# Reordering one reciprocal and one product, and moving eight subtractions from VectorE to GpSimd, in an attention and two-mixer kernel

## The chip, the cores and the metric

The kernel runs on one core of a Trainium2 chip. The metric is device microseconds (us) for one execution. Of the kernel before, three timed runs stand: 431.26, 432.77 and 432.91 us, with the median at 432.77.

## The reference

The inputs are q, k and v of 2 batches × 8 heads × 768 rows × 64. Three layers follow one another. Everything is float32.

```
scores = q @ k^T / sqrt(64), kept where the key is among the first 4 or within the last 128; softmax; @ v
x      = heads side by side: 2 x 768 x 512

theta  = x @ w_theta
zr, zi = x * cos(theta), x * sin(theta)
u      = x + w_tok_r @ zr + w_tok_i @ zi          (products over the 768 tokens)
x      = u + relu(u @ w_ch)

h      = relu(x @ w_in);  u, v = halves of h
v      = layer norm of v (mean, variance, 1e-6)
out    = (u * (w_spatial @ v + b_spatial)) @ w_out
```

## The kernel before

Matrix products of full accuracy are made of three: each operand is split into a high part (rounded to the format of the product) and a rest, the "low" part, that is the operand minus its high part. `product` (L1137 to L1141) issues low × high, high × low and high × high into one bank. So each product waits for a rest somewhere. The names end in `_hi` or `h` and `_lo` or `l`.

**Attention.** The 16 heads are taken in pairs: 4 pairs × 2 batches × 6 row tiles make 48 matrices m. TensorE, VectorE and ScalarE each run `group(g)` for g up to 23, with two matrices in each, and four matrices (two groups) form a unit u. On TensorE a group is: scores of matrices 2g and 2g+1, times v of 2g−4 and 2g−3, transposes of the probabilities of 2g−2 and 2g−1, and then in even groups the turn of four output tiles (`turn_o`), in odd ones the turn of the normalised tiles of x (`turn_x`). `scores(m)` waits for the exponentials of m−2, since there are two banks of scores. On VectorE a group is, for each of the two matrices, a masked fold of the scores (L867) and two row maxima (L873); then in odd groups `normalise` (L900), which multiplies the turned output by the reciprocals of the sums; then the two `diagonal` products (L880), which wait for the transposes; and at the end of an even group `weights` (L894), the reciprocal of four tiles' sums, 128x8. On ScalarE a group is the exponentials of 2g, in even groups `total` (L603), which writes the sums into `den`, the exponentials of 2g+1, and the copies of the turned probabilities (L582), which wait for the diagonals. There is one `den` and one `rden`: `total(u)` waits for the reciprocal of unit u−1 (`s_rden`), and `weights(u)` for the normalisation of unit u−1.

The heads' inputs are split on GpSimd (`split_pair`, five instructions for each head pair of a batch), which also makes `v_d`, splits w_theta in between (`split_theta`, L479 and L481) and, behind all that, the first six tiles of the token weights (`split_tok`).

**Theta.** x lies transposed in `x_t`. `theta(t)` for the 12 row tiles multiplies it by w_theta: 12 matmuls a tile. It waits for the rest of its tile, `xtl`. ScalarE makes the high part (`x_high`, L575), VectorE the rest (`x_low`, L886). The tiles 0 to 3 lie in the end of the attention stage; the tiles 4 to 11 come behind a branch. There VectorE works by pairs of tiles k: `x_low` of tiles 2k+4 and 2k+5, then `reduce(k)`, four steps on each of the two tiles that bring the angle into the range of the sine (L1006, L1009, L1012, L1016; the first and the last are tensor_scalar from SBUF to SBUF). ScalarE rounds the turns (`rounded`) before and makes the cosines behind (`cosines(k)`: L687 and L690).

**Token products.** There are 16 turns: cosine or sine, batch, and column tile of 128. For each turn VectorE multiplies x by the cosine (`z_product`, L1028), ScalarE makes the high part (`z_high`, L702) and GpSimd the rest (`z_low`, L510); TensorE's `token_block(turn)` waits for the rest and writes bank `turn % 2`, and `add_y` adds the bank to `x_t`. Turn 0 needs the cosines of tiles 0 to 5, so of the pairs 0 to 2. Theta's pairs lie in the banks 0, 1, 2, 0, 3, 2 (`theta_ps`), the pair 3 in bank 0.

The order on each engine is written out by hand; there is no planner. The layers behind (w_ch, w_in, the spatial product and w_out) are not touched by the change.

## Time and profile before

| | |
|---|---|
| median of three timed runs | 432.77 us |
| the profiled execution | 431.02 us |
| its span | 429.2 us |
| TensorE matmul busy | 407.1 us, 95% |
| VectorE busy | 207.4 us, 48% |
| ScalarE busy | 172.3 us, 40% |
| GpSimd busy | 188.4 us, 44% |

The profile is one execution. The span runs from its first to its last instruction; the profiled execution's own time lies a little above it. In the rows, PE is TensorE, PEld its weight loads, DVE is VectorE, ACT ScalarE, POOL GpSimd. L and a number is the line in the kernel. A bracket behind a row says how long the engine was idle before it and what the trace puts down as the end of that; "xN" says that N instructions are merged in the row, and its time is then from the first one's start to the last one's end. Matmuls overlap, so that the times of neighbouring rows of TensorE can't be added; the distances of their starts can.

### The profile page before, as it was taken

The page shows a single profiled execution, that of the slowest core. Times are in us where ns is not written, and L with a number is a line of the kernel's source. Part 1 is how long each engine was busy: PE and PEld are TensorE (multiplying, and loading weights), DVE is VectorE, ACT ScalarE, POOL GpSimd, SP SyncE. Part 2 cuts the span into 40 slices and gives each one's busy share as a digit, 9 for nine tenths or more (in the row PEclk, how much of TensorE's full clock was granted, in tenths as well). Part 3 has the DMA queues.
Part 4 walks back from the last instruction along what each step waited for, and adds up shares of the span by engine and source line. Part 5 has one row for each costly group of instructions (what it writes and reads, how often), then busy time and mean ns, then how long its engine had stood idle before and what let it go on. Part 6 is the DMA issues. An engine that isn't in the chain of part 4 may idle for free.

```text
span 429.2 us, 6948 instructions
## 1 busy us (share of the span) xinstructions
PE 407.1 (95%) x2616; PEld 359.9 (84%) x2616; DVE 207.4 (48%) x432; ACT 172.3 (40%) x440; POOL 188.4 (44%) x135
## 2 busy tenths in 40 slices
PE   3998998998999899999999999999999999999996
PEld 2777777777878799999999978878888799999885
DVE  5676676777199943313326466156154213224221
ACT  4667767767288533313330044134223301101220
POOL 4948878995000788767635000000000474342442
PEclk9999999999999999999999999999999999999999
DMA  8566544210000300050000240000002000000222
GB/s 247 209 218 234 167 150 152 77 36 2 4 2 2 98 2 0 2 195 2 0 2 0 82 176 0 2 0 1 0 5 92 0 2 2 0 0 0 98 99 98
DMA packets 9986, 26.35 MB, mean 61 GB/s; under 512 B 1248, under 2 KB 2528, under 8 KB 9952
## 3 DMA queue, kind: packets, MB, share of 16 engines
q1 hardware_dynamic: 8592, 21.71, 14.5%
q0 software_dynamic: 1072, 4.19, 3.0%
q8 instruction: 20, 0.33, 0.3%
q14 instruction: 14, 0.11, 0.1%
q10 hardware_dynamic: 288, 0.00, 0.0%
HBM read 22.76 MB, written 3.15 MB: 60 GB/s over the span
## 4 chain that ended last, share of the span: by engine, by line
PE 84%; DVE 8%; ACT 4%; issue 2%; DMA 1%; POOL 0%; SPq 0%; ACTq 0%
PE ps L1139 22%; PE ps L1141 22%; PE ps L1140 22%; PE ps L1194 7%; PE ps L1161 5%; PE ps L1171 3%; ACT probs L569 2%; PE ps L1209 1%; DVE ps L1009 1%; DVE sin_sb L1012 1%; DVE xtl L886 1%; DMA k_raw<-in_k_t 1%; PE ps L1173 1%; DVE p_d L880 1%; DVE cos_sb L1006 1%
## 5 line engine op out<-in xcount | busy, mean ns | idle before, releaser
L1139 PE MATMUL ps<-tok_hi,zl 128*128 128x384 f32 x192 | 64.2, 335 | 1.7 <-POOL zl L510 1.7
L1140 PE MATMUL ps<-tok_lo,zh 128*128 128x384 f32 x192 | 64.1, 334 | 0.0
L1141 PE MATMUL ps<-tok_hi,zh 128*128 128x384 f32 x192 | 64.1, 334 | 0.0
L1034 DVE TENSOR_TENSOR x_t<-ps,x_t 128x768 f32<-128x768 f32 x16 | 15.3, 957 | 58.6 <-PE ps L1141 58.5
L569 ACT ACTIVATE probs<-ps,neg_max 128x132 f32<-128x132 f32 (+1 forms) x96 | 35.3, 383 | 10.1 <-DVE neg_max L873 9.4
L510 POOL TENSOR_TENSOR zl<-cos_sb,zh 128x768 fp32r<-128x768 f32 x8 | 19.4, 2429 | 44.0 <-ACT zh L702 44.0
L542 POOL DMA_DIRECT2D wo_raw<-in_moe_w_out x1 | 0.8, 791 | 86.0 <-PE ps L1141 86.0
L1139 PEld LDWEIGHTS ps<-tok_hi,zl 128*128 128x128 f32 x192 | 36.0, 188 | 2.1 <-POOL zl L510 2.1
L1140 PEld LDWEIGHTS ps<-tok_lo,zh 128*128 128x128 f32 x192 | 36.0, 188 | 0.0
L1141 PEld LDWEIGHTS ps<-tok_hi,zh 128*128 128x128 f32 x192 | 36.0, 188 | 0.0
L537 POOL TENSOR_TENSOR vl<-vn_sb,vh 128x768 fp32r<-128x768 f32 x8 | 19.6, 2447 | 37.2 <-ACT vh L752 37.2
L1139 PE MATMUL ps<-sp_hi,vl 128*128 128x384 f32 x96 | 32.2, 335 | 0.7 <-ACT gate_t L779 0.7
L1140 PE MATMUL ps<-sp_lo,vh 128*128 128x384 f32 x96 | 32.1, 334 | 0.0
L1141 PE MATMUL ps<-sp_hi,vh 128*128 128x384 f32 x96 | 32.1, 334 | 0.0
L1161 PE MATMUL ps<-k_hi,q_lo 64*128 64x260 f32 (+1 forms) x96 | 18.3, 374 | 13.9 <-ACT probs L569 8.1
L510 POOL TENSOR_TENSOR zl<-sin_sb,zh 128x768 fp32r<-128x768 f32 x8 | 20.8, 2604 | 20.6 <-ACT zh L702 20.6
L1117 DVE TENSOR_TENSOR mixed<-ps,b_row 128x768 f32<-128x768 f32 x8 | 7.7, 958 | 43.1 <-PE ps L1141 43.1
L1161 PEld LDWEIGHTS ps<-k_hi,q_lo 64*128 64x128 f32 x96 | 10.0, 197 | 20.5 <-issue 18.3
L557 POOL TENSOR_TENSOR gl<-gate_t,gh 128x512 fp32r<-128x512 f32 x12 | 15.4, 1287 | 23.1 <-ACT gh L801 23.1
L873 DVE TENSOR_REDUCE neg_max<-ps 128x1 f32<-128x132 f32 (+1 forms) x96 | 23.7, 289 | 1.7
L867 DVE COPY_PREDICATED ps<-tri_r,ps 128x256 f32<-128x256 int32 (+1 forms) x40 | 17.1, 428 | 14.9 <-PE ps L1161 14.8
L760 ACT ACTIVATE x2h<-x 128x512 fp32r<-128x512 f32 x12 | 7.6, 632 | 39.5 <-DVE x L1057 39.5
(141 smaller groups left out, 1103.1 us busy)
## 6 DMA issues: line engine op xcount, KB each, us to landing
tok_raw<-in_w_tok SPq DMA_DIRECT2D x6, 768.0 KB, 6.3
v_raw<-in_v_p SPq DMA_DIRECT2D x8, 384.0 KB, 3.0
out<-o_sb SPq DMA_DIRECT2D x12, 256.0 KB, 2.0
k_raw<-in_k_t SPq DMA_DIRECT2D x7, 394.0 KB, 5.0
q_raw<-in_q_t SPq DMA_DIRECT2D x7, 384.0 KB, 4.2
sp_raw<-in_w_sp SPq DMA_DIRECT2D x3, 768.0 KB, 6.3
in_raw<-in_moe_w_in POOLq DMA_DIRECT2D x1, 2048.0 KB, 8.2
th_raw<-in_moe_w_theta SPq DMA_DIRECT2D x1, 1024.0 KB, 8.9
```

The lines of the kernel that those rows point to most:

```text
L510: pool.tensor_tensor(zl[turn % 2][:, :, :], trig[c][:, b * TILES:(b + 1) * TILES, n * P:(n + 1) * P], zh[turn % 2][:, :, :].bitcast(F32), ...
L537: pool.tensor_tensor(vl[b][:, :, :], vn_sb[:, b * TILES:(b + 1) * TILES, bass.ds(n * P, P)], vh[b][:, :, :].bitcast(F32), ALU.subtract).th ...
L557: pool.tensor_tensor(gl[b][:, :, :], gate_t[:, :, bass.ds((2 * n + b) * P, P)], gh[b][:, :, :].bitcast(F32), ALU.subtract).then_inc(s_gl[b ...
L569: act.activation(probs[m % 4][:, cols, h], s_ps[m % 2][:, h, cols], ACT.Exp, bias=neg_max[:, m % 2, h:h + 1], accum_out=sums[:, m % GT, h: ...
L867: dve.copy_predicated(s_ps[m % 2][:, :, cols], mask[:, cols].bitcast(I32).unsqueeze(1).broadcast_to([P, 2, width]), s_ps[m % 2][:, :, sour ...
L873: dve.tensor_reduce(neg_max[:, m % 2, h:h + 1], s_ps[m % 2][:, h, cols], AX.X, ALU.max, negate=True).then_inc(s_max, 1)
L1034: dve.tensor_tensor(x_t[part].rearrange("p o (h t) -> p (o h) t", h=2), banks[turn % 2][:, :, 0:HALFSEQ], x_t[part].rearrange("p o (h t) - ...
L1139: pe.matmul(dst, w_lo, m_hi, start=first, stop=False)
L1140: pe.matmul(dst, w_hi, m_lo, start=False, stop=False)
L1141: return pe.matmul(dst, w_hi, m_hi, start=False, stop=last)
L1161: mm = pe.matmul(s_ps[m % 2][:, h, 0:keys.stop - keys.start], q_part[rows, tile], k_part[rows, keys], start=(part == 0), stop=(part == 2))
L1194: mm = pe.matmul(o_ps[rows, cols], values[:, rows], turned[h], start=(j == 0), stop=(j == len(parts) - 1))
```

## The change

Four edits.

- On VectorE, `weights(u)` moves from the end of the even group 2u+4 to the odd group 2u+3, behind `normalise` and ahead of the diagonals. With that the call of `weights(UNITS - 2)` behind the groups goes too, as the last group has it.
- The rests of x for theta's tiles 4 to 11 go from VectorE to GpSimd, in a new function `x_rest`. There they stand behind the token weights' splits and ahead of the first `z_low` and of the load of w_ch.
- `z_product(0)` moves on VectorE ahead of `reduce(3)`, and on ScalarE `z_high(0)`, with a wait for an iota that is long made, moves ahead of `rounded` of tiles 8 and 9 and `cosines(3)`.
- Since turn 0 of the token products may now start while the theta pair 3 is still in bank 0, the turns take the banks the other way round: `banks[(turn + 1) % 2]`, in `token_block` and in `add_y`.

```diff
--- before.py
+++ after.py
@@ -517,6 +517,14 @@
                 pool.wait_ge(s_ch_w, 2 * piece + 1)
                 pool.tensor_tensor(ch_lo[part], ch_raw[part], ch_hi[part].bitcast(F32), ALU.subtract).then_inc(s_ch_w, 1)
 
+            def x_rest(t):
+
+                pool.wait_ge(s_xth[t % 2], t // 2 + 1)
+                pool.tensor_tensor(xtl[x_set(t)][:, :, :], x_t[:, :, t * P:(t + 1) * P], xth[x_set(t)][:, :, :].bitcast(F32),
+                                   ALU.subtract).then_inc(s_xtl[t % 2], 1)
+
+            for t in range(4, GT):
+                x_rest(t)
             z_low(0)
             for b in range(2):
                 pool.wait_ge(s_theta[b], GT // 2)
@@ -711,11 +719,11 @@
                     rounded(2 * k + b)
                 if k >= 1:
                     cosines(k - 1)
+            act.wait_ge(s_g_iota, 1)
+            z_high(0)
             for b in range(2):
                 rounded(2 * (HALVES + 1) + b)
             cosines(HALVES)
-            act.wait_ge(s_g_iota, 1)
-            z_high(0)
             for b in range(2):
                 act.wait_ge(s_theta[b], HALVES + 2)
             z_high(1)
@@ -905,12 +913,12 @@
 
                 for m in (2 * g, 2 * g + 1):
                     maxima(m)
-                if g % 2 == 1 and g >= 5:
-                    normalise((g - 5) // 2)
+                if g % 2 == 1:
+                    if g >= 5:
+                        normalise((g - 5) // 2)
+                    weights((g - 3) // 2)
                 for m in (2 * g - 2, 2 * g - 1):
                     diagonal(m)
-                if g % 2 == 0 and g >= 4:
-                    weights((g - 4) // 2)
 
             first_low_q(0)
             first_low_k()
@@ -927,7 +935,6 @@
             by_general = dve.value_load(general[0:1, 0:1])
             for g in range(GROUPS - 2, GROUPS):
                 group(g)
-            weights(UNITS - 2)
             for t in range(2):
                 x_low(t)
             for m in (ALL - 2, ALL - 1):
@@ -1032,7 +1039,7 @@
                 dve.wait_ge(s_zused, turn + 1)
                 part = (slice(None), slice(n, n + 1), slice(b * SEQ, (b + 1) * SEQ))
                 dve.tensor_tensor(x_t[part].rearrange("p o (h t) -> p (o h) t", h=2),
-                                  banks[turn % 2][:, :, 0:HALFSEQ],
+                                  banks[(turn + 1) % 2][:, :, 0:HALFSEQ],
                                   x_t[part].rearrange("p o (h t) -> p (o h) t", h=2), ALU.add).then_inc(s_u, 1)
 
 
@@ -1080,14 +1087,11 @@
                                       rstd[:, t:t + 1], ALU.subtract, ALU.mult).then_inc(s_vn, 1)
 
             for k in range(TILES):
-                if k < TILES - 2:
-                    for b in range(2):
-                        x_low(2 * k + 4 + b)
+                if k == HALVES:
+                    z_product(0)
                 reduce(k)
                 if k >= HALVES:
-                    z_product(k - HALVES if k == HALVES else k - HALVES + 1)
-                if k == HALVES:
-                    z_product(1)
+                    z_product(k - HALVES + 1)
 
             def input_low(c):
                 dve.wait_ge(s_in_hi, c + 1)
@@ -1320,7 +1324,7 @@
                         pe.wait_ge(s_wlo, c * TILES + s + 1)
                     for g in range(2):
                         cols = slice(g * HALFSEQ, (g + 1) * HALFSEQ)
-                        mm = product(banks[turn % 2][:, g, 0:HALFSEQ], zh[turn % 2][:, s, :], zl[turn % 2][:, s, :],
+                        mm = product(banks[(turn + 1) % 2][:, g, 0:HALFSEQ], zh[turn % 2][:, s, :], zl[turn % 2][:, s, :],
                                      tok_hi[:, c * TILES + s, cols], tok_lo[:, c * TILES + s, cols], s == 0,
                                      s == TILES - 1)
                 mm.then_inc(s_zused, 1)
```

VectorE in the attention stage, before: an odd group's end (from `x_sb`, the normalisation) and the even group behind it. `ps` are the scores or the turned probabilities in PSUM, `p_d` the diagonal products, `rden` the reciprocals.

```order
L900 TENSOR_TENSOR x_sb<-ps,rden 128x4x128
L880 TENSOR_TENSOR p_d_90<-ps,tri_c 128x256
L880 TENSOR_TENSOR p_d_91<-ps,tri_c 128x256
L867 COPY_PREDICATED ps<-unseen,ps 128x2x128
L873 TENSOR_REDUCE neg_max<-ps 128x1 x2
L867 COPY_PREDICATED ps<-tri_r,ps 128x2x132
L873 TENSOR_REDUCE neg_max<-ps 128x1 x2
L880 TENSOR_TENSOR p_d_90<-ps,tri_c 128x256
L880 TENSOR_TENSOR p_d_91<-ps,tri_c 128x256
L894 RECIPROCAL rden<-den 128x8
```

And now:

```order
L908 TENSOR_TENSOR x_sb<-ps,rden 128x4x128
L902 RECIPROCAL rden<-den 128x8
L888 TENSOR_TENSOR p_d_90<-ps,tri_c 128x256
L888 TENSOR_TENSOR p_d_91<-ps,tri_c 128x256
L875 COPY_PREDICATED ps<-unseen,ps 128x2x128
L881 TENSOR_REDUCE neg_max<-ps 128x1 x2
L875 COPY_PREDICATED ps<-tri_r,ps 128x2x132
L881 TENSOR_REDUCE neg_max<-ps 128x1 x2
L888 TENSOR_TENSOR p_d_90<-ps,tri_c 128x256
L888 TENSOR_TENSOR p_d_91<-ps,tri_c 128x256
```

The reciprocal has gone from behind the even group's two diagonals to the place between the odd group's normalisation and its diagonals. What ends the even group is a diagonal.

VectorE at the end of theta, before: the rests of tiles 10 and 11 (`xtl`), the four steps of pair 3, and two cosine products (`cos_sb<-x_sb,cos_sb`).

```order
L886 TENSOR_TENSOR xtl_132<-x_t,xth_128 128x512
L886 TENSOR_TENSOR xtl_133<-x_t,xth_129 128x512
L1006 TENSOR_SCALAR cos_sb<-cos_sb 128x512 x2
L1009 TENSOR_TENSOR ps<-ps,cos_sb 128x512 x2
L1012 SCALAR_TENSOR_TENSOR sin_sb<-cos_sb,ps 128x512 x2
L1016 TENSOR_SCALAR sin_sb<-sin_sb 128x512 x2
L1028 TENSOR_TENSOR cos_sb<-x_sb,cos_sb 128x6x128 x2
L1006 TENSOR_SCALAR cos_sb<-cos_sb 128x512 x2
```

And now, from the last steps of pair 2 on:

```order
L1019 SCALAR_TENSOR_TENSOR sin_sb<-cos_sb,ps 128x512 x2
L1023 TENSOR_SCALAR sin_sb<-sin_sb 128x512 x2
L1035 TENSOR_TENSOR cos_sb<-x_sb,cos_sb 128x6x128
L1013 TENSOR_SCALAR cos_sb<-cos_sb 128x512 x2
L1016 TENSOR_TENSOR ps<-ps,cos_sb 128x512 x2
L1019 SCALAR_TENSOR_TENSOR sin_sb<-cos_sb,ps 128x512 x2
L1023 TENSOR_SCALAR sin_sb<-sin_sb 128x512 x2
L1035 TENSOR_TENSOR cos_sb<-x_sb,cos_sb 128x6x128
L1013 TENSOR_SCALAR cos_sb<-cos_sb 128x512 x2
```

The rests are gone, and the first cosine product stands ahead of pair 3's steps; the second one has stayed behind them.

GpSimd behind the last split of the first six token weight tiles, before (`zl` are the rests of z, `ch_raw` is the load of w_ch):

```order
L467 TENSOR_TENSOR tok_lo<-tok_raw,tok_hi 128x768
L510 TENSOR_TENSOR zl_140<-cos_sb,zh_138 128x768
L523 DMA ch_raw<-in_moe_w_ch 128x4x512
L510 TENSOR_TENSOR zl_141<-cos_sb,zh_139 128x768
```

And now:

```order
L467 TENSOR_TENSOR tok_lo<-tok_raw,tok_hi 128x768
L523 TENSOR_TENSOR xtl_130<-x_t,xth_126 128x512
L523 TENSOR_TENSOR xtl_131<-x_t,xth_127 128x512
L523 TENSOR_TENSOR xtl_132<-x_t,xth_128 128x512
L523 TENSOR_TENSOR xtl_133<-x_t,xth_129 128x512
L523 TENSOR_TENSOR xtl_130<-x_t,xth_126 128x512
L523 TENSOR_TENSOR xtl_131<-x_t,xth_127 128x512
L523 TENSOR_TENSOR xtl_132<-x_t,xth_128 128x512
L523 TENSOR_TENSOR xtl_133<-x_t,xth_129 128x512
L510 TENSOR_TENSOR zl_140<-cos_sb,zh_138 128x768
L531 DMA ch_raw<-in_moe_w_ch 128x4x512
L510 TENSOR_TENSOR zl_141<-cos_sb,zh_139 128x768
```

Eight rests of x of 128x512 have come in between, two for each pair of tiles, into four buffers in turn.

## Rows read from the trace of the kernel before

**Rows 1.** Busy time by engine in one stretch: us, engines (instructions), PEclk, DMA.

```profile
24.00:97.00 73.00, 66.11 (x782) 55.19 (x780) 51.10 (x158) 51.97 (x207) 57.52 (x48) 1.00 0.46 152
```

**Rows 2.** The waits: engine, line, waited for: us in total, times, longest.

```profile
ACT den L603 <- DVE rden L894: 15.6, 10, 1.9
...
PE ps L1161 <- ACT probs L569: 8.1, 11, 0.8
```

**Rows 3.** Timeline: start, us, engine, line, work, xcount, [idle before, releaser].

```profile
81.12 0.21 ACT L603 ACTIVATE den<-sums 128x8 f32<-128x8 f32 x1 [1.87 <-DVE rden L894]
...
82.17 0.39 PE L1161 MATMUL ps<-k_hi,q_lo 64*128 64x260 f32 x2 [0.83 <-ACT probs L569]
```

**Rows 4.** Timeline of TensorE: first scores of five groups, and one turn of x.

```profile
72.78 0.39 PE L1161 MATMUL ps<-k_hi,q_lo 64*128 64x260 f32 x2
...
77.04 0.33 PE L1161 MATMUL ps<-k_hi,q_lo 64*128 64x128 f32 x2
...
80.71 0.39 PE L1161 MATMUL ps<-k_hi,q_lo 64*128 64x260 f32 x2
...
84.89 0.60 PE L1209 MATMUL ps<-ident,x_sb 128*128 128x128 f32 x4
85.42 0.39 PE L1161 MATMUL ps<-k_hi,q_lo 64*128 64x260 f32 x2
...
88.68 0.33 PE L1161 MATMUL ps<-k_hi,q_lo 64*128 64x128 f32 x2
```

**Rows 5.** Timeline of VectorE: folds and maxima of one group, normalisation of another.

```profile
86.11 0.43 DVE L867 COPY_PREDICATED ps<-tri_r,ps 128x256 f32<-128x256 int32 x1 [0.59 <-PE ps L1161]
...
87.44 0.50 DVE L873 TENSOR_REDUCE neg_max<-ps 128x1 f32<-128x132 f32 x2
...
99.85 0.68 DVE L900 TENSOR_TENSOR x_sb<-ps,rden 128x512 f32<-128x512 f32 x1
```

**Rows 6.** Timeline of TensorE behind the last group.

```profile
101.75 0.44 PE L1194 MATMUL ps<-p_t,v_raw 128*64 128x128 f32 x4 [0.46 <-ACT p_t L582]
```

**Rows 7.** Timeline of GpSimd: last step of the fourth pair's split.

```profile
35.83 1.83 POOL L460 TENSOR_TENSOR q_lo<-q_raw,q_hi 128x768 fp32r<-128x768 f32 x1
```

**Rows 8.** Timeline of TensorE: that pair's first scores.

```profile
40.42 0.33 PE L1161 MATMUL ps<-k_hi,q_lo 64*128 64x128 f32 x2
```

**Rows 9.** Timeline of TensorE: theta's tile 4, and the first token product.

```profile
118.92 0.47 PE L1139 MATMUL ps<-th_hi,xtl 128*128 128x512 f32 x1 [0.35 <-issue]
...
142.66 0.44 PE L1139 MATMUL ps<-tok_hi,zl 128*128 128x384 f32 x1 [1.69 <-POOL zl L510]
```

**Rows 10.** Timeline of VectorE: two rests, the fourth theta pair, what follows.

```profile
132.88 1.28 DVE L886 TENSOR_TENSOR xtl<-x_t,xth 128x512 fp32r<-128x512 f32 x2
134.09 0.75 DVE L1006 TENSOR_SCALAR cos_sb<-cos_sb 128x512 f32<-128x512 f32 x2
...
137.82 1.81 DVE L1028 TENSOR_TENSOR cos_sb<-x_sb,cos_sb 128x768 f32<-128x768 f32 x2
```

**Rows 11.** Timeline of ScalarE: last step of the third pair's cosines, first high parts.

```profile
133.81 1.33 ACT L690 ACTIVATE cos_sb<-cos_sb,half_pi 128x512 f32<-128x512 f32 x2
...
139.88 1.56 ACT L702 ACTIVATE zh<-cos_sb 128x768 fp32r<-128x768 f32 x2
```

**Rows 12.** GpSimd's rests of a 128x512 piece: duration ns min/median/max.

```profile
L481 POOL TENSOR_TENSOR th_lo<-th_raw,th_hi x4: 1280/1282/1287, 41.8 to 77.0; 128x512 fp32r<-128x512 f32 x4
```

**Rows 13.** Timeline of GpSimd: the first two low parts of z.

```profile
140.79 1.82 POOL L510 TENSOR_TENSOR zl<-cos_sb,zh 128x768 fp32r<-128x768 f32 x1 [38.19 <-ACT zh L702]
...
143.73 2.88 POOL L510 TENSOR_TENSOR zl<-cos_sb,zh 128x768 fp32r<-128x768 f32 x1
```

**Rows 14.** Busy time by engine in a stretch of the token products (columns of Rows 1).

```profile
150.00:200.00 50.00, 50.00 (x291) 50.00 (x290) 16.30 (x18) 16.32 (x27) 37.91 (x23) 1.00 0.12 43
```

**Rows 15.** Timeline of VectorE and GpSimd in one place.

```profile
147.22 2.43 DVE L1016 TENSOR_SCALAR sin_sb<-sin_sb 128x512 f32<-128x512 f32 x2
...
147.47 1.90 POOL L467 TENSOR_TENSOR tok_lo<-tok_raw,tok_hi 128x768 fp32r<-128x768 f32 x1
```

## The prediction

> **What bounds the kernel now.** I read the waits first, then the timeline where they stand, then the stretches. From 24 to 97 us the attention stage runs, and TensorE, the engine that is busy longest, is so for 66.11 of 73.00 us at full granted clock [rows 1]: some 7 us are open there, and most have one name. The list of waits has ScalarE's `den` waiting for VectorE's reciprocal 15.6 us in 10 places, and TensorE's scores waiting for ScalarE's exponentials 8.1 us in 11 [rows 2]. Rows 3 show how the two hang together: ScalarE has stood still 1.87 us for VectorE's reciprocal, which stands behind both diagonals, and runs `den` at 81.12, in the middle of its group, with the second matrix's exponentials queued behind; TensorE needs those before the scores two matrices on, and starts them at 82.17 after 0.83 us idle [rows 3]. That repeats in every group of odd number from 5 to 23, ten times; the eleventh wait of the list is group 3's, ahead of the first `den` that waits.
>
> The second place is the passage from theta to the token products. Theta's last product ends and the first token product starts at 142.66 after 1.69 us idle for `zl` [rows 9]. From theta's tile 4 at 118.92 to the end at 142.66 − 1.69 = 140.97 TensorE does eight tiles, 2.76 us each, without a gap: this stage is TensorE's, and only its end and its beginning can be won or lost.
>
> **The change, part by part.**
>
> *The reciprocal.* It goes from the end of an even group to the odd group ahead of it, behind `normalise` and before the diagonals. `den` is then known a whole group early, so all ten waits of `den` go. What a stall costs is more than the idle share of it: a full group with a stall runs 85.42 − 80.71 = 4.71 us and one without 80.71 − 77.04 = 3.67; a short one (it holds a first tile, which has fewer products) 77.04 − 72.78 = 4.26 with and 88.68 − 85.42 = 3.26 without [rows 4]. That is 1.04 and 1.00 us.
>
> Not all of it comes back, since in odd groups the turn of x waits for `normalise`, and that for VectorE's two folds and maxima. Without a stall these start 86.11 − 85.42 = 0.69 us into the group and end at 87.44 + 0.50, 2.52 in; `normalise` adds 0.68 [rows 4, 5], and the turn starts at 3.2. From a turn to the next group are 85.42 − 84.89 = 0.53 us [rows 4], so no odd group is shorter than 3.73. A full one gains 4.71 − 3.73 = 0.98, a short one 4.26 − 3.73 = 0.53. Of the ten, groups 7, 9, 13, 15, 19 and 21 are full and 5, 11 and 17 short: 6 × 0.98 + 3 × 0.53 = 7.5 us. Group 23 has no scores behind it. There TensorE waits for the copied probabilities until 101.75 [rows 6], behind `normalise`, which starts at 99.85 [rows 5], and two diagonals; VectorE is nearly in one piece there, so I count 0.2 us. The reciprocal itself, eight values a partition and so shorter than the smallest reduction (two take 0.50 [rows 5]), now lies ahead of the diagonals; the copies behind them are wanted only after the next group's scores, which hide it, except in group 23, where it is in the 0.2. Sum: 7.7 us; from below 4.3 if a wait of VectorE halves each (ten times 0.43), from above 9 × 1.03 + 0.4 = 9.7.
>
> *The rests to GpSimd.* Eight rests of 128x512 leave VectorE, where two take 134.09 − 132.88 = 1.21 us [rows 10], and cost 1.28 each on GpSimd by the same kind of piece [rows 12]. GpSimd has nothing else there: it waits 38.19 us for the first `zh` [rows 13]. In its queue they stand behind the token weights' splits, which are over long before, and ahead of the first low part of z and the load of w_ch; that load waits for the end of theta anyway. The first rest gates theta's tile 4 and comes 1.28 − 0.61 = 0.67 us later. The row has TensorE there at 118.92, with its last 0.35 us put down to issue and not to the rest [rows 9], so the cost is between 0 and 0.67; I take 0.15. The later ones have 2.76 us of product each as cover.
>
> *The cosine product ahead of the fourth pair, and its high part on ScalarE.* In VectorE's row the fourth pair's steps run from 134.09 to 137.82 and the product behind them [rows 10]; the third pair's cosines, all it needs, are ready at 133.81 + 1.33 = 135.14 [rows 11]. Now: product 135.2 to 136.1 (half of 1.81), high part 0.78 (half of 1.56), low part 1.82 [rows 10, 11, 13], with hand-overs 139.0. TensorE comes at 140.97 + 0.15 = 141.1. So the 1.69 us go, with 2.1 us in hand; the rests' contention below eats most of it. The token product's bank changes place with its partner because the fourth pair still lies in the first one; that costs nothing. What is late next is the second token product: its low part hangs behind the fourth pair's steps, which now end 137.82 + 1.3 = 139.1 at best, then cosines, high and low part: before, it was begun 143.73 − 137.82 = 5.9 us behind the steps and took 2.88 [rows 10, 13], now done at 139.1 + 5.9 + 2.9 = 147.9 at worst. A token product is 36 matmuls, and 291 run in 50.00 us [rows 14]: 6.19 us, so it is wanted at 141.1 + 6.2 = 147.3. In those 5.9 us ScalarE also made the first high part (0.78) and GpSimd the first low part, which now come earlier; I leave 0.1 us for it.
>
> *Contention.* At 147.22 two clamps of VectorE, which take 0.75 us elsewhere, took 2.43, with a subtraction of GpSimd beside them from 147.47 for 1.90; and GpSimd's `zl` at 143.73 took 2.88 instead of 1.82 [rows 10, 13, 15]. One engine stands still while the other works. So each rest can hold one of VectorE's rounding or clamping steps up for up to 1.28 us. Before the first cosine product I count two whole hits (2.6 us) and two of about half (1.3) in the first and third pair, less the 2 × 1.21 us that VectorE no longer spends there: the cosines are 1.5 us later, and of 2.1 us in hand 0.6 remain. With one hit more, 0.7 of the 1.69 are lost; I expect 1.69 − 0.15 − 0.15 = 1.4 us from theta.
>
> The Trainium skill, page SBUF — State Buffer, section Who interferes with whom, calls this a lock held for the whole instruction, that tensor_scalar from SBUF to SBUF takes and GpSimd's work too. By that rule, the trace agrees: 2.43 against 0.75. Its Perfetto Trace Analysis page, section Optimizing Scalar/DVE Operations, says that offloading between these two engines might not help; taken at its word, theta would bring nothing and the gain be the reciprocal's 7.7 us alone.
>
> **Sum.** 7.7 + 1.4 = 9.1, less the 0.1 above: 9.0 us. The profiled execution took 431.02 us (span 429.2), and the median of the three timed runs is 432.77, 1.75 above it. From the profiled one I come to 422.0, from the median to 423.8; I give the middle, 423.0.
>
> **Rivals.**
> - *VectorE takes the reciprocal's place.* If folds, `normalise`, reciprocal and diagonals become one chain from group to group, each odd group gives 0.4 instead of 0.98: 4.3 + 1.0 = 5.3 us, 426.6. For: VectorE is busy 51.10 of 73.00 us, ScalarE 51.97 [rows 1], and will be at three quarters. Against: the diagonals end some 4.2 us into the group, before the next folds can start at 3.73 + 0.69.
> - *GpSimd's splits come too late.* The fourth pair's last rest ends at 35.83 + 1.83 = 37.66, its scores start at 40.42 [rows 7, 8]: 2.8 us in hand, of which the first two stalls removed take up to 2.0. Later pairs move with their loads, which move with TensorE. If one pair is late at each of four boundaries by 0.7 us, 2.8 of the 9.0 are lost: 425.7.
> - *All comes back.* Ten times 1.0 and 1.7: 11.7 less 0.6 for group 23, 11.1 us, 420.8. The short groups' wait for `normalise` speaks against it.
> - *Slower: the locks reach theta's products.* Tile 8's rest waits for its high part, that for ScalarE's first cosines, these for VectorE's clamps, and a clamp for a rest. From about 0.6 us of lateness at tile 8 on each further us lands on TensorE, twice, at tiles 8 and 10. At most eight rests of 1.28 us, 10.3 us, can be laid onto that chain; with the reciprocal's part at its lower bound of 4.3 it is 431.9 + 6.0 = 437.9. It decides above 6.5 us of loss. Against: rests 4 to 7 are done before the second pair, and two engines that wait by turns don't wait for all.
> - *The change doesn't do what it says* (the reciprocal's early wait stalls VectorE as long): 431.9.
>
> **How the numbers follow.** Forecast 0.60 (420 to 425.5), VectorE's chain 0.13, GpSimd's splits 0.05, all back 0.15, nothing 0.04, slower 0.03. The range 419.5 to 427.5 leaves out about 1 in 10 and the edges of the cases. A measurement tells 0.5%, 2.2 us, from no change; faster by more than that is everything but the last two, 0.93; within it 0.05; slower 0.02, since a part of the lock case stays within the 2.2 us.
>
> **What would show it.** `den` has no wait for the reciprocal; TensorE's scores wait for exponentials once, in group 3; odd groups take 3.7 to 3.8 us and the turn of x waits a little in them; the rests stand at 1.28 us on GpSimd; VectorE's clamps show a few of over 1 us; TensorE passes from theta to the tokens without idling, and theta's tiles keep 2.76 us. The prediction is wrong if scores still wait for exponentials or for GpSimd's splits, if odd groups stay over 4.2 us, or if theta's tiles 8 or 10 wait for a rest.

## The result, and the profile after

The changed kernel takes 428.63 us (median of five runs, 428.04 to 429.67); the kernel before took 432.77 (five runs, 431.26 to 432.99). The ratio is 0.992, with a 95% interval of 0.9895 to 0.9945. So it is faster, by 4.1 us where 9.8 were forecast, and lies above the top of the range, 427.5. The profiled execution took 429.54 us, with a span of 427.7. Most executions of the kernel before are of two kinds, near 431.2 us with a mean granted clock of 0.999 or 1.000 and near 432.9 with 0.994 to 0.996; its median is of the second kind and its profiled execution, 431.02, of the first, so that the spans below differ by 1.5 us where the medians differ by 4.1.

| TensorE reaches | before, us | after, us | difference |
|---|---|---|---|
| the last group's first scores | 96.96 | 90.18 | −6.8 |
| theta's tile 4 | 118.92 | 112.33 | −6.6 |
| the first token product | 142.66 | 134.22 | −8.4 |
| the third token product | 155.27 | 151.14 | −4.1 |
| the fourth token product | 161.51 | 160.03 | −1.5 |
| the end of the span | 429.2 | 427.7 | −1.5 |

The two expected gains are both there, 8.4 us together at the first token product. By the start of the fourth, 6.9 of them are given back, and behind it both kernels take the same 267.7 us to the end of the span.

The waits of the changed kernel, TensorE's ones of interest (columns as in rows 2):

```profile
PE ps L1143 <- DVE x_t L1041: 4.2, 1, 4.2
...
PE ps L1213 <- DVE x_sb L908: 1.2, 4, 0.4
```

The scores' ten waits for exponentials [rows 2] have gone with `den`'s, and 1.2 us of waits for the normalised x have come, as announced. New is the first row: one wait of 4.2 us for VectorE's addition to `x_t`, `add_y`. It has no counterpart before.

TensorE's timeline of an odd group (46.62 to 50.39, a short one) answers to rows 4:

```profile
46.62 0.39 PE L1165 MATMUL ps<-k_hi,q_lo 64*128 64x260 f32 x2
...
49.80 0.66 PE L1213 MATMUL ps<-ident,x_sb 128*128 128x128 f32 x4 [0.27 <-DVE x_sb L908]
50.39 0.33 PE L1165 MATMUL ps<-k_hi,q_lo 64*128 64x128 f32 x2
```

The odd group takes 3.77 us where a stalled short one took 4.26. The turn of x at 49.80 waits 0.27 us for `x_sb`. All odd groups from 7 to 21 lie between 3.68 and 3.77 us. The floor of 3.73 set by the normalisation is real in the short ones, 3.77 where 3.26 was enough for a short group without that wait [rows 4]; the four waits for `x_sb` are those of groups 5, 11, 17 and 23. In groups 9 and 15 (3.68 and 3.69) TensorE's own work is the limit.

The passages of theta, which answer to rows 9:

```profile
112.33 0.47 PE L1143 MATMUL ps<-th_hi,xtl 128*128 128x512 f32 x1 [0.58 <-POOL xtl L523]
...
134.22 0.44 PE L1143 MATMUL ps<-tok_hi,zl 128*128 128x384 f32 x1
...
151.14 0.69 PE L1143 MATMUL ps<-tok_hi,zl 128*128 128x384 f32 x1 [4.17 <-DVE x_t L1041]
...
160.03 0.33 PE L1143 MATMUL ps<-tok_hi,zl 128*128 128x384 f32 x1
```

Tile 4 waits 0.58 us for GpSimd's rest, where it had 0.35 us of issue. The first token product starts without an idle bracket. Then the third waits 4.17 us, and the fourth starts at 160.03.

What it waits for is the addition of the first turn's result, since turn 2 writes the bank of turn 0. In the kernel before, VectorE made that addition here, and TensorE began the third turn here:

```profile
150.44 0.94 DVE L1034 TENSOR_TENSOR x_t<-ps,x_t 128x768 f32<-128x768 f32 x1
...
155.27 0.33 PE L1139 MATMUL ps<-tok_hi,zl 128*128 128x384 f32 x1
```

So it was done at 151.38 (150.44 + 0.94), and wanted at 155.27: 3.9 us in hand, which no view of waits shows. Now VectorE's timeline from theta's tile 4 to the addition, with the long rows:

```profile
111.33 2.56 DVE L1013 TENSOR_SCALAR cos_sb<-cos_sb 128x512 f32<-128x512 f32 x2 [4.76 <-ACT cos_sb L689]
...
121.49 2.57 DVE L1013 TENSOR_SCALAR cos_sb<-cos_sb 128x512 f32<-128x512 f32 x2 [0.80 <-ACT cos_sb L689]
...
126.37 1.96 DVE L1023 TENSOR_SCALAR sin_sb<-sin_sb 128x512 f32<-128x512 f32 x2
130.33 0.96 DVE L1035 TENSOR_TENSOR cos_sb<-x_sb,cos_sb 128x768 f32<-128x768 f32 x1 [2.00 <-ACT cos_sb L698]
...
138.87 2.15 DVE L1023 TENSOR_SCALAR sin_sb<-sin_sb 128x512 f32<-128x512 f32 x2
140.94 2.60 DVE L1035 TENSOR_TENSOR cos_sb<-x_sb,cos_sb 128x768 f32<-128x768 f32 x1
...
146.53 2.82 DVE L1023 TENSOR_SCALAR sin_sb<-sin_sb 128x512 f32<-128x512 f32 x2
149.28 0.94 DVE L1035 TENSOR_TENSOR cos_sb<-x_sb,cos_sb 128x768 f32<-128x768 f32 x1
150.15 0.94 DVE L1041 TENSOR_TENSOR x_t<-ps,x_t 128x768 f32<-128x768 f32 x1
```

and GpSimd's beside it:

```profile
110.89 5.41 POOL L523 TENSOR_TENSOR xtl<-x_t,xth 128x512 fp32r<-128x512 f32 x4 [12.09 <-ACT xth L583]
121.05 2.73 POOL L523 TENSOR_TENSOR xtl<-x_t,xth 128x512 fp32r<-128x512 f32 x2 [4.75 <-ACT xth L583]
125.33 2.73 POOL L523 TENSOR_TENSOR xtl<-x_t,xth 128x512 fp32r<-128x512 f32 x2 [1.55 <-ACT xth L583]
...
137.93 1.84 POOL L510 TENSOR_TENSOR zl<-cos_sb,zh 128x768 fp32r<-128x768 f32 x1 [1.94 <-ACT zh L710]
139.72 1.02 POOL L465 CAST tok_hi<-tok_raw 128x768 fp32r<-128x768 f32 x1
140.82 1.91 POOL L467 TENSOR_TENSOR tok_lo<-tok_raw,tok_hi 128x768 fp32r<-128x768 f32 x1
...
146.30 0.83 POOL L465 CAST tok_hi<-tok_raw 128x768 fp32r<-128x768 f32 x1
147.21 1.86 POOL L467 TENSOR_TENSOR tok_lo<-tok_raw,tok_hi 128x768 fp32r<-128x768 f32 x1
```

Rows of two clamps or roundings that took 0.75 us [rows 10] take 2.56, 2.57, 1.96, 2.15 and 2.82, and one product takes 2.60 instead of 0.95. The first three stand beside the rests (110.89 to 116.30, and the rows at 121.05 and 125.33), the last three beside GpSimd's second low part of z (137.93 to 139.77) and its splits of the token weights (139.72 to 142.73, and 146.30 to 149.07). At 130.33 VectorE has also stood still for 2.00 us, until ScalarE's cosines were there for the product that the change put ahead. Measured from theta's tile 4 on, the addition starts 37.8 us later (150.15 − 112.33), before it was 31.5: 6.3 us late, against 3.9 in hand and 1.85 by which TensorE comes earlier. 6.3 − 3.9 + 1.85 = 4.25 is the wait, measured as 4.17.

The rows also tell what the 6.3 us are made of. The six long rows hold 10.0 us more than their usual length, where before there was one of them, 2.43 instead of 0.75 [rows 15], so 8.3 more. The waits for ScalarE are 0.80 and 2.00. Against that, VectorE has six rests less between the two points, 3.6 us, and starts on the clamps 1.35 us sooner against tile 4 (119.27 − 118.92 before, 111.33 − 112.33 now). That makes 8.3 + 2.8 − 3.6 − 1.35 = 6.15.

The second part of the loss is the clock. Stretches of the changed kernel (columns as in rows 1, the granted clock third from the end):

```profile
145.00:150.00 5.00, 1.98 (x12) 1.66 (x10) 5.00 (x6) 1.24 (x3) 3.99 (x3) 0.98 0.00 0
150.00:155.00 5.00, 3.86 (x12) 3.86 (x13) 4.55 (x5) 3.02 (x6) 2.94 (x2) 0.50 0.01 2
155.00:160.00 5.00, 5.00 (x26) 5.00 (x25) 0.00 (x0) 0.00 (x0) 2.33 (x2) 0.83 0.01 3
```

From 150 to 155 us the granted clock is 0.50, which is the 1.2 GHz level, and the third turn takes 160.03 − 151.14 = 8.9 us instead of 6.2. In this execution the wait ahead of it is followed by a loss of 2.7 us more.

### The profile page after: what moved, and what is told of

Its sections match the earlier page's. It is cut to its first block, busy times and chain, and to the rows that moved or that the text cites. A ratio compares the mean times of both kernels' runs of the same rounds, so it can differ in the third digit from the quotient of the medians.

```text
span 427.7 us, 6948 instructions
## 1 busy us (share of the span) xinstructions
PE 408.8 (96%) x2616; PEld 361.2 (84%) x2616; DVE 211.8 (50%) x424; ACT 174.3 (41%) x440; POOL 198.0 (46%) x143
## 4 chain that ended last, share of the span: by engine, by line
PE 82%; DVE 11%; ACT 3%; issue 1%; DMA 1%; SPq 0%; ACTq 0%; DVEq 0%
PE ps L1143 22%; PE ps L1144 21%; PE ps L1145 21%; PE ps L1198 7%; PE ps L1165 5%; PE ps L1175 3%; DVE cos_sb L1013 2%; PE ps L1213 1%; DVE ps L1016 1%; DVE sin_sb L1023 1%; DVE sin_sb L1019 1%; PE ps L1206 1%; DVE cos_sb L1035 1%; DMA k_raw<-in_k_t 1%; DVE ps L875 1%
## 5 line engine op out<-in xcount | busy, mean ns | idle before, releaser
L1143 PE MATMUL ps<-tok_hi,zl 128*128 128x384 f32 x192 | 65.5, 341 | 4.2 <-DVE x_t L1041 4.2
L1144 PE MATMUL ps<-tok_lo,zh 128*128 128x384 f32 x192 | 65.2, 340 | 0.0
L1145 PE MATMUL ps<-tok_hi,zh 128*128 128x384 f32 x192 | 65.1, 339 | 0.0
L1144 PEld LDWEIGHTS ps<-tok_lo,zh 128*128 128x128 f32 x192 | 36.9, 192 | 0.0
L1145 PEld LDWEIGHTS ps<-tok_hi,zh 128*128 128x128 f32 x192 | 36.9, 192 | 0.0
L510 POOL TENSOR_TENSOR zl<-cos_sb,zh 128x768 fp32r<-128x768 f32 x8 | 17.7, 2207 | 17.8 <-ACT zh L710 17.8
L590 ACT ACTIVATE p_t<-ps 128x384 f32<-128x384 f32 (+1 forms) x48 | 20.6, 474 | 6.6 <-DVE p_d L888 6.0
L467 POOL TENSOR_TENSOR tok_lo<-tok_raw,tok_hi 128x768 fp32r<-128x768 f32 x12 | 22.4, 1869 | 1.0
```

The costliest lines, as they stand in the source:

```text
L467: pool.tensor_tensor(tok_lo[:, tile, :], tok_raw[:, tile, :], tok_hi[:, tile, :].bitcast(F32), ALU.subtract).then_inc(s_wlo, 1)
L510: pool.tensor_tensor(zl[turn % 2][:, :, :], trig[c][:, b * TILES:(b + 1) * TILES, n * P:(n + 1) * P], zh[turn % 2][:, :, :].bitcast(F32), ...
L590: act.activation(p_t[m % 2][:, cols], pt_ps[m % 2][:, cols], ACT.Copy).then_inc(s_ptc, 1)
L1143: pe.matmul(dst, w_lo, m_hi, start=first, stop=False)
L1144: pe.matmul(dst, w_hi, m_lo, start=False, stop=False)
L1145: return pe.matmul(dst, w_hi, m_hi, start=False, stop=last)
```

## The experiments

All were compared with the kernel before on the same chip, whose medians there were 432.03, 431.80 and 432.07 us. Here are all of them, the ratio with its 95% interval:

| kernel | us | ratio | idle of TensorE at the first four turns |
|---|---|---|---|
| changed kernel | 428.63 | 0.992 (0.9895 to 0.9945) | third 4.2, DVE |
| reciprocal alone | 424.68 | 0.983 (0.9796 to 0.9863) | first 2.2, POOL |
| theta edits alone | 436.28 | 1.0097 (1.0066 to 1.0128) | third 4.1, DVE |
| addition earlier | 424.40 | 0.9821 (0.9792 to 0.9851) | fourth 1.7, POOL |
| rests on VectorE | 426.81 | 0.9889 (0.9852 to 0.9926) | third 2.9, DVE |
| product back behind | 425.99 | 0.9858 (0.9823 to 0.9892) | first 2.5, POOL |
| two products and addition earlier | 427.32 | 0.9896 (0.9871 to 0.9922) | fourth 3.0, DVE |
| later splits | 424.25 | 0.9823 (0.9798 to 0.9849) | third 0.6, DVE |
| two products, addition, later splits | 423.06 | 0.9798 (0.9772 to 0.9823) | none |
| the same once more | 423.09 | 0.9794 (0.9769 to 0.9818) | none |
| the same, rests on VectorE | 422.49 | 0.9774 (0.975 to 0.9797) | none |
| later splits, rests on VectorE | 422.95 | 0.979 (0.9765 to 0.9814) | none |
| normalisation in the middle | 426.04 | 0.9857 (0.9833 to 0.9881) | none (its loss is in the attention stage) |

My theory after the result (A): the attention part is as forecast; the loss is VectorE's lateness at the first addition, and the clock behind the wait. The rivals are named in the texts.

**The reciprocal alone.** The kernel before with

```diff
-                if g % 2 == 1 and g >= 5:
-                    normalise((g - 5) // 2)
+                if g % 2 == 1:
+                    if g >= 5:
+                        normalise((g - 5) // 2)
+                    weights((g - 3) // 2)
                 for m in (2 * g - 2, 2 * g - 1):
                     diagonal(m)
-                if g % 2 == 0 and g >= 4:
-                    weights((g - 4) // 2)
...
-            weights(UNITS - 2)
```

> The kernel before with the reciprocal's move alone. Theory A (attention gained what was forecast, and the rest was lost between theta and the third token product): the last group's scores start near 90.2 us instead of 96.96, TensorE still idles 1.69 us ahead of the first token product, no wait for the first addition to x_t, the granted clock stays at full: about 7 us under the kernel before, 425.8. Theory B (a faster attention stage itself makes the later trouble, since GpSimd and VectorE meet at other places): the wait for the addition of the first turn is there too, and the time is that of the changed kernel, 428 to 429.

Measured: 424.68 us, 7.35 under the kernel before (and 1.1 under A's 425.8), and 4 us under the change as a whole. TensorE's first token product, and VectorE's first addition:

```profile
136.31 0.44 PE L1138 MATMUL ps<-tok_hi,zl 128*128 128x384 f32 x1 [2.15 <-POOL zl L510]
...
144.09 0.94 DVE L1033 TENSOR_TENSOR x_t<-ps,x_t 128x768 f32<-128x768 f32 x1
```

The addition is done at 145.03 (144.09 + 0.94); TensorE comes to the third turn at 148.90, 3.9 us later, as in the kernel before. The faster attention stage makes no wait there: theory B falls.

**The theta edits alone.** The changed kernel with the reciprocal where it was.

```diff
-                if g % 2 == 1:
-                    if g >= 5:
-                        normalise((g - 5) // 2)
-                    weights((g - 3) // 2)
+                if g % 2 == 1 and g >= 5:
+                    normalise((g - 5) // 2)
                 for m in (2 * g - 2, 2 * g - 1):
                     diagonal(m)
+                if g % 2 == 0 and g >= 4:
+                    weights((g - 4) // 2)
```

> The changed kernel with the reciprocal's move undone, so the theta edits alone. Theory A: 1.7 us are won ahead of the first token product, then TensorE waits 4 to 5 us for the first turn's addition and runs the third turn partly at the lower clock level, 2.5 us more: 4 to 5 us over the kernel before, 437. Theory B: no such wait; 431, or a little under the kernel before.

Measured: 436.28 us, 4.25 over the kernel before. The waits:

```profile
PE ps L1166 <- ACT probs L577: 7.3, 10, 0.8
...
PE ps L1144 <- DVE x_t L1042: 4.1, 1, 4.1
```

The scores wait again, and the addition's wait is 4.1 us as in the changed kernel. The two parts of the change nearly add up: −7.35 and +4.25 are −3.1, the whole was −4.1 in its own comparison.

**The addition earlier.**

```diff
                 if k >= HALVES:
                     z_product(k - HALVES + 1)
+                if k == HALVES + 1:
+                    add_y(0)
...
             for turn in range(TURNS):
-                add_y(turn)
+                if turn:
+                    add_y(turn)
```

> The changed kernel with the first turn's addition to x_t moved from behind the fourth cosine product to ahead of the last theta pair's steps on VectorE. Theory A (its place in VectorE's row is what TensorE waits for, and the lower clock follows the wait): no wait ahead of the third turn, clock at full, but the fourth cosine product is now 0.9 us later than before and the fourth turn may wait 1 to 2 us: 422 to 424. Theory C (the third turn waits for its high and low part, or for GpSimd, and the addition is only what ended last by a little): 427 to 428.5.

Measured: 424.40 us, just over the top of what A had. VectorE's addition and TensorE's next wait:

```profile
143.59 0.94 DVE L1041 TENSOR_TENSOR x_t<-ps,x_t 128x768 f32<-128x768 f32 x1
...
155.05 0.41 PE L1146 MATMUL ps<-tok_hi,zl 128*128 128x384 f32 x1 [1.69 <-POOL zl L510]
```

The addition starts 6.6 us earlier, the third turn doesn't wait, and the clock is full throughout; the fourth turn waits 1.69 us for its low part, since product 3 is later. Theory C falls: it was the addition's place in the row. In the profiled executions the fourth turn starts at 155.05 instead of 160.03, 5.0 us earlier: the wait and the clock, 4.2 and 2.7, less 1.7 of the new wait and 0.1 by which tile 4 comes later. The medians are only 4.2 us apart; the changed kernel's profiled execution lies 0.9 us above its median.

**Rests on VectorE.**

```diff
-            for t in range(4, GT):
-                x_rest(t)
             z_low(0)
...
             for k in range(TILES):
+                if k < TILES - 2:
+                    for b in range(2):
+                        x_low(2 * k + 4 + b)
                 if k == HALVES:
                     z_product(0)
```

> The changed kernel with the eight rests back on VectorE, the first cosine product still ahead. Theory A1 (the rests on GpSimd hold VectorE's rounding and clamping up, and this made its chain late): the first addition ends before TensorE wants it, by about 1 us, no wait; 423 to 424. Theory A2 (what made the chain late is the cosine product standing ahead of the fourth pair and waiting there for ScalarE, not the rests): the wait for the addition stays, 2 us or more, and the time is 426 or more.

Measured: 426.81 us, as A2 had it. TensorE's start on theta's tile 4, VectorE's product put ahead and first addition, and TensorE's wait:

```profile
111.85 0.47 PE L1144 MATMUL ps<-th_hi,xtl 128*128 128x512 f32 x1
...
128.49 0.96 DVE L1033 TENSOR_TENSOR cos_sb<-x_sb,cos_sb 128x768 f32<-128x768 f32 x1 [1.07 <-ACT cos_sb L696]
...
148.32 0.95 DVE L1039 TENSOR_TENSOR x_t<-ps,x_t 128x768 f32<-128x768 f32 x1
...
149.32 0.44 PE L1144 MATMUL ps<-tok_hi,zl 128*128 128x384 f32 x1 [2.92 <-DVE x_t L1039]
```

A wait of 2.92 us stays, so the rests are not the main cause. Still, moving them to GpSimd made the addition later, not earlier, though VectorE had eight instructions less: 1.8 us by the times of the two traces (150.15 against 148.32), 1.35 measured from tile 4 (37.82 against 36.47), which itself starts 0.5 us sooner here. The product at 128.49 still waits 1.07 us, and the three long rows behind the fourth pair are as long as in the changed kernel (2.15, 2.60 and 2.85 us).

**The product back behind the fourth pair.**

```diff
             for k in range(TILES):
-                if k == HALVES:
-                    z_product(0)
                 reduce(k)
+                if k == HALVES:
+                    z_product(0)
```

and on ScalarE `z_high(0)` back behind `cosines(HALVES)`.

> The changed kernel with the first cosine product and its high part back behind the fourth pair's steps; the rests stay on GpSimd. Theory A: VectorE no longer waits 2.0 us in front of that product, so the first addition comes some 2 us earlier against theta; in exchange the first low part comes late and TensorE idles 2 to 3 us ahead of the first token product. That idle time moves the third turn back as well, so the wait for the addition shrinks to 0 to 1 us: 424.5 to 426.5. Theory D (the early product is no part of the loss, the rests alone are): the wait for the addition stays at 3 us or more, 428 or more.

Measured: 425.99 us, inside A's range. TensorE's first token product, the stretch in which it stands, and VectorE's only long row behind the rests, with the first addition:

```profile
136.70 0.45 PE L1143 MATMUL ps<-tok_hi,zl 128*128 128x384 f32 x1 [2.50 <-POOL zl L510]
...
135.00:140.00 5.00, 3.30 (x12) 3.30 (x13) 5.00 (x10) 3.82 (x7) 4.97 (x3) 0.74 0.30 64
...
141.26 2.40 DVE L1023 TENSOR_SCALAR sin_sb<-sin_sb 128x512 f32<-128x512 f32 x2
...
144.85 0.96 DVE L1041 TENSOR_TENSOR x_t<-ps,x_t 128x768 f32<-128x768 f32 x1 [0.32 <-PE ps L1145]
```

TensorE idles 2.50 us there and none at the third turn, as A had it; the clock falls here too, to 0.74 on the mean of five us. Theory D falls: the early product is a large part of the loss at the addition. Tile 4 starts at 112.18 here, so the addition starts 32.67 us behind it instead of 37.82 and waits for TensorE. Of these 5.15 us, 2.00 are the wait for the cosines; the rest comes from the three long rows, of which one of 2.40 us is left; GpSimd's low parts and splits have moved here too. So what a wait costs in VectorE's row also depends on which work of GpSimd the row then meets.

**Two products and the addition earlier.** On VectorE the products 2 and 3 and `add_y(0)` stand ahead of the last pair's steps, on ScalarE `z_high(3)` ahead of the last cosines.

```diff
                 reduce(k)
-                if k >= HALVES:
-                    z_product(k - HALVES + 1)
+                if k == HALVES:
+                    z_product(1)
+                if k == HALVES + 1:
+                    z_product(2)
+                    z_product(3)
+                    add_y(0)
...
             z_high(2)
+            z_high(3)
             cosines(HALVES + 2)
             for turn in range(3, 3 + TILES):
-                z_high(turn)
+                if turn > 3:
+                    z_high(turn)
```

> The changed kernel with cosine products 2 and 3 and the first turn's addition ahead of the last theta pair's steps on VectorE, and the fourth turn's high part ahead of the last cosines on ScalarE. Theory A: neither the third nor the fourth turn waits, and TensorE runs from theta's tile 4 through all 16 turns without idling: the attention stage's 7 us and theta's 1.7 us both count, 421.5 to 422.5. Theory E (the last pair's steps, now later, make the fifth turn wait instead): 423.5 or more.

Measured: 427.32 us, 4.8 above A's range and within E's. My expectation missed in the same way as the prediction. VectorE's second addition, and TensorE's wait:

```profile
155.26 0.95 DVE L1043 TENSOR_TENSOR x_t<-ps,x_t 128x768 f32<-128x768 f32 x1
...
156.27 0.69 PE L1150 MATMUL ps<-tok_hi,zl 128*128 128x384 f32 x1 [3.02 <-DVE x_t L1043]
```

The first addition is early now, at 144.38, and the second stands behind the last pair's steps and a product that waits for ScalarE: the fourth turn waits 3.02 us. I had looked for the next late thing among the products again (theory E named the fifth turn), not at the next addition: E has the time, but not the place.

**Later splits.** GpSimd's second six token-weight splits, wanted only at turn 8, begin two turns later.

```diff
             for turn in range(1, TILES + 1):
                 z_low(turn)
-                split_tok(TILES + turn - 1)
+                if turn >= 3:
+                    split_tok(TILES + turn - 3)
+            split_tok(2 * TILES - 2)
             z_low(TILES + 1)
+            split_tok(2 * TILES - 1)
```

> The changed kernel with the second six token-weight splits on GpSimd begun two turns later; nothing else moves. Theory A (of the lateness of VectorE's chain about 5 us come from clamps and a product that stand still while GpSimd splits token weights, at 138.9, 140.9 and 146.5 us in the changed kernel's trace): those three rows go back to 0.75, 0.95 and 0.75 us, the first addition ends before 146.8 us, the wait and the lower clock go, and the time is 421.5 to 423. Theory F (GpSimd's splits only fill time in which VectorE would have waited anyway): the wait stays above 2 us, 426 or more.

Measured: 424.25 us, 1.25 over A's range and far from F's. The three VectorE rows that A named, the addition, and what is left of the wait:

```profile
139.10 1.52 DVE L1026 TENSOR_SCALAR sin_sb<-sin_sb 128x512 f32<-128x512 f32 x2
140.54 0.95 DVE L1038 TENSOR_TENSOR cos_sb<-x_sb,cos_sb 128x768 f32<-128x768 f32 x1
...
144.47 1.51 DVE L1026 TENSOR_SCALAR sin_sb<-sin_sb 128x512 f32<-128x512 f32 x2
...
146.77 0.94 DVE L1044 TENSOR_TENSOR x_t<-ps,x_t 128x768 f32<-128x768 f32 x1
...
147.77 0.44 PE L1146 MATMUL ps<-tok_hi,zl 128*128 128x384 f32 x1 [0.57 <-DVE x_t L1044]
```

They took 2.15, 2.60 and 2.82 us and now 1.52, 0.95 and 1.51: 3.6 of the 5.1 us come back, the rest is held up by GpSimd's low parts of z. The addition starts 3.6 us earlier against tile 4 and the wait is 0.57 us at a full clock. Nothing moved in VectorE's order here; that GpSimd works at another time was enough. By the Trainium skill's page SBUF — State Buffer, section Who interferes with whom, an instruction of the one engine that takes the shared ports stops the other's for its whole length; the rows of the changed kernel agree: two clamps took 2.82 us instead of 0.75 beside a rounding of 0.83 and a split of 1.86.

**Both remedies together**, the two edits above in one kernel, run twice:

> The reordering of the products and the addition, and the later token-weight splits, together. Theory A: each of them alone already takes the wait away, so both together bring nothing more than the better one: 421.5 to 422.5, TensorE without idle time from theta's tile 4 to the last turn. Theory E or F: 424 or more.

> The kernel with the reordered products and addition and the later splits once more, to have it on the same chip as its variants: 422.7 to 423.4.

Measured: 423.06 and 423.09 us, 0.6 over the upper end of the first expectation, within the second. TensorE has no idle row in the first four turns, and the clock is full.

**The same with the rests on VectorE, and the later splits with the rests on VectorE.**

> The reordered products and addition with the later splits, and the eight rests back on VectorE. Theory A: with the first two additions early enough, it makes no difference which engine makes the rests; TensorE idles nowhere from theta's tile 4 to the last turn and starts that tile 0.2 us earlier: within 0.5 us of the same kernel with the rests on GpSimd. Theory G (the move of the rests is itself worth something, since VectorE has too much to do): 1 us or more slower than that kernel, with a wait for an addition or a low part.

> The changed kernel with the rests back on VectorE and the later splits, products and additions in the changed kernel's order. Theory A: the rests alone gone left a wait of 2.9 us, the later splits alone 0.6 us; together the addition ends about 2 us before it is wanted, no wait: 423 to 424. Rival (the two remedies act on the same lateness, so one more doesn't help): a wait of 0.5 us or more stays, 424.3 or more.

Measured: 422.49 and 422.95 us, on the same chip as 423.09 for the kernel with the rests on GpSimd. The three intervals overlap, so none is shown to be the best; the move of the rests bought nothing that these runs can tell, and theory G falls. With 9.0 to 9.6 us under the kernel before, all three beat both kernels, by intervals that don't meet the changed kernel's. The cheapest edit of the changed kernel among them is the last: rests back, splits later. Against the reciprocal alone (0.9796 to 0.9863) the interval of the first of the two (0.975 to 0.9797) just touches, and those of the others overlap: that any theta edit is worth something beside the reciprocal is likely by the medians, 1.6 to 2.2 us on two chips, but hardly shown.

**The normalisation in the middle.** The kernel with both remedies, and

```diff
-                for m in (2 * g, 2 * g + 1):
-                    maxima(m)
+                maxima(2 * g)
+                if g % 2 == 1 and g >= 5:
+                    normalise((g - 5) // 2)
+                maxima(2 * g + 1)
                 if g % 2 == 1:
-                    if g >= 5:
-                        normalise((g - 5) // 2)
                     weights((g - 3) // 2)
```

> The reordered products and addition with the later splits, rests on GpSimd, and in odd attention groups the normalisation between the two matrices' folds instead of behind both. Theory A (in odd groups the turn of x waits for the normalisation, which sets their 3.77 us): TensorE's four waits for x_sb, 1.2 us in all, go, odd groups come to 3.6 to 3.7 us, and the time is 0.5 to 1 us under the same kernel without this edit. Rival (the second matrix's exponentials, 0.7 us later now, become what the scores wait for): equal or slower, with waits of scores for exponentials.

Measured: 426.04 us, 3 us over the same kernel without the edit. The rival was right in the outcome, with another place. Its waits and three starts of scores:

```profile
PE ps L1208 <- ACT p_t L593: 2.6, 4, 1.5
...
73.00 0.33 PE L1175 MATMUL ps<-k_hi,q_lo 64*128 64x128 f32 x2
...
73.65 0.39 PE L1175 MATMUL ps<-k_hi,q_lo 64*128 64x260 f32 x2
...
77.41 0.39 PE L1175 MATMUL ps<-k_hi,q_lo 64*128 64x260 f32 x2
```

The wait for x_sb has gone and TensorE's products with v wait for the copied probabilities instead, 2.6 us in 4 places; behind a normalisation in the middle also the second scores of the next group are late (73.65 stands 0.65 behind 73.00, where 0.39 is usual), and that group took 4.41 us. The attention groups are bound by VectorE's and ScalarE's order as much as by TensorE's now.

## Why the prediction was wrong

The reciprocal's part came out nearly as forecast. The theta part, forecast as a gain of 1.4 us, cost 4.25 us when it was run alone.

**Right: what the reciprocal costs and gives.** The forecast had 7.7 us; the last group's scores came 6.8 us earlier, the kernel with the reciprocal alone is 7.35 us faster. The floor of 3.73 us for odd groups, by which it was less than ten times 1.04, was measured as 3.68 to 3.77. Neither VectorE's chain nor GpSimd's splits of the heads took its place.

**Right: the first token product.** The gap of 1.69 us has gone (1.85 by the starts). It was close: the first low part starts at 132.31 and takes 1.86 us, so it is done at 134.17, and TensorE starts at 134.22; the prediction had 0.6 us in hand after its contention.

**Mis-sized: the first rest.** 0.15 was taken, with 0 to 0.67 as bounds. TensorE waited 0.58 us at tile 4, where 0.35 had been issue, and the stage's start lost 0.2 us against the last groups. With the rests back on VectorE the tile starts 0.5 us sooner in one kernel (111.85) and 0.1 sooner in another (112.23), so the runs size this term no closer than that. The rests take 1.36 us each on GpSimd, not 1.28.

**Wrong: "What is late next is the second token product."** That is the step that failed. The second product ran without a wait; late next was the first turn's addition to `x_t`, on the same engine in the same row, behind two more pairs' steps and two more products. The swap of the banks is not the cause, turn 2 waits for turn 0's addition in both kernels. But the diff showed `add_y`, and the prediction has no term for it. To see it, one had to ask for each thing that TensorE waits for in that stage (the semaphore `s_zl` of the low parts, and `s_u` of the additions from the third turn on) how much it had in hand: 3.9 us here. Its price was 4.2 us of wait. None of the signs that the prediction named for being wrong came: all of them lie ahead of the first token product.

**Mis-sized: contention.** The prediction took the lock from rows 15 and counted hits only ahead of the first product, 1.5 us. Ahead of it 4.8 us of hits came where 3.9 were counted. Behind it there were three more, 1.4, 1.65 and 2.1 us, 5.1 together (2.15, 2.60 and 2.82 against 0.75, 0.95 and 0.75), where the kernel before has one of 1.7. GpSimd's splits did not come earlier for it: the first one starts 27.65 us behind tile 4 before (its rounding stands at 146.57) and 27.39 now. It is VectorE's chain that was late by then and met them with more of its steps. The later splits took 3.6 us of the hits back and showed it. The sentence that GpSimd "has nothing else there" was true of the rests' place and said nothing on what stands behind them in its queue.

**Left out: a product in front of its operand's engine.** The move put `z_product(0)` where VectorE had to wait for ScalarE, 2.00 us in the changed kernel and 1.07 with the rests on VectorE. The prediction charged 1.3 us for it, to the fourth pair's steps and for the second low part alone. By its own rows VectorE would stand from 134.09 to 135.2 and then take 0.9 for the product, 2.0 in all; measured from tile 4, these steps ended 3.7 us later than before (134.94 − 112.33 against 137.82 − 118.92). Nothing was charged to what stands behind them.

**Left out: the clock.** The third turn ran partly at the lower level, 2.7 us in the profiled execution.

The rival on the slower side had the right mechanism, locks, at the wrong place: no tile of theta waited for a rest after tile 4. The likeliest case as a sum, 423.0, is what the two remedies reach (423.06). That is luck: it takes two further edits.

## What to carry to other kernels

When an engine's row is lengthened or put in another order, list for every semaphore that the bounding engine waits for in the stage how long it was done ahead of its wait, and charge the new lateness against each; a margin stands in no list of waits, only in the distance of two rows. A short idle time of TensorE can cost more than it lasts. Work moved to GpSimd is not off VectorE's path where both read SBUF, and a row of VectorE that comes late can meet other work of GpSimd than it did before, and so come later still.

## What the runs showed of the hardware

The granted clock against the idle time of TensorE that went before, in the passage from theta to the tokens of the profiled executions: after 1.69 us (kernel before, and with the addition earlier) and 2.15 us (reciprocal alone) it stayed at full; after 2.50 us (product back) it was 0.74 over the next five us; with 2.92 us (rests on VectorE) starts of low products lay 0.96 us apart instead of 0.52 until 153.0, 3.7 us into the turn; with 4.17 us the same lasted until 156.9, 5.7 us into it. The length of the idle time alone does not settle it. Of the four executions with the product back two have a mean granted clock of 0.999 (424.85 and 425.31 us) and two of 0.995 and 0.996 (426.67 and 426.96 us), and the kernel before shows both levels too, while the kernel with the addition earlier, whose trace has the same wait of 1.69 us, has 1.000 in all four. What decides it stays open, and where in the executions without a trace the clock fell is not on record.

VectorE's and GpSimd's instructions held each other up for nearly a whole instruction of the other, with no change of any operand: a product of VectorE took 2.60 us instead of 0.95 beside a split of 1.91, and GpSimd's `zl` 2.88 instead of 1.82 [rows 13]. And in the changed kernel two rests on VectorE took 3.29 us where the next two took 1.29, hidden behind TensorE's other work; GpSimd's last token-weight split ahead of theta stands beside the first of them:

```profile
96.06 3.29 DVE L894 TENSOR_TENSOR xtl<-x_t,xth 128x512 fp32r<-128x512 f32 x2 [1.84 <-ACT xth L583]
...
101.15 1.29 DVE L894 TENSOR_TENSOR xtl<-x_t,xth 128x512 fp32r<-128x512 f32 x2 [0.23 <-ACT xth L583]
...
96.64 2.17 POOL L467 TENSOR_TENSOR tok_lo<-tok_raw,tok_hi 128x768 fp32r<-128x768 f32 x1
```
